# Gate values applied in other places on VectorE, and a later start for GpSimd's token mixing, in a recurrence plus two-expert-layer kernel

## What was changed

The gate multiplies leave their places in sets 0, 2 and 4. Blocks 0, 1 and 2 are multiplied in the last three steps of the second group; blocks 3, 4 and 5 in sets 1, 3 and 4 of the third group, before the additions to the second block of the set. In set 0, one of the two `most_up` reductions moves ahead of the additions to the second block, where a block's multiplies were; the other stays behind them. GpSimd's queue gets a wait ahead of `mix_tokens(0)`: it starts only when VectorE has finished the row scaling that ends step 3 of the second group (`s_rows` at 2).

```diff
@@ -893,6 +893,7 @@
             pool.wait_ge(s_lmax, 1)
             nc.gpsimd.partition_all_reduce(gmax[:], lmax[:], P, RMAX).then_inc(s_gmax, 1)
+            pool.wait_ge(s_rows, 2)
             mix_tokens(0)
             pair_lo(0)
             most_of(2)
@@ -2344,8 +2345,6 @@
                 first_tile, second_tile = tiles_within(i)
                 j, soon, ends = n // FPAIRS, g + 1, not is_fast(g + 1)
-                if weighing:
-                    weigh(2 * j)
                 if n == (1 if g == FIRST_FAST else 0):
                     most_down(soon)
@@ -2364,13 +2363,13 @@
                 fast_take(i, 0, 2 * j, g % 2, range(1, NSUB))
                 if second_tile:
                     x_lo(1, *second_tile)
-                if weighing:
-                    weigh(2 * j + 1)
+                if weighing and n == 0:
+                    most_up(soon, 0)
+                if weighing and n in (1, 3, 4):
+                    weigh({1: 3, 3: 4, 4: 5}[n])
                 fast_take(i, 1, 2 * j + 1, g % 2, range(NSUB - 1))
                 if n == 0:
-                    most_up(soon, 0)
-                if n == 0 and g == FIRST_FAST:
-                    most_up(soon, 1)
+                    most_up(soon, 1 if weighing else 0)
                 if n == (2 if g == FIRST_FAST else 1) and not ends:
                     factors(soon)
                     shares(soon)
@@ -2408,6 +2407,8 @@
                     factors(FIRST_FAST)
                 if k == STEPS - 1:
                     shares(FIRST_FAST)
+                if k >= STEPS - 3:
+                    weigh(k - (STEPS - 3))
@@ -2474,7 +2475,7 @@
             for i in range(ALL_SETS):
                 g, n = FIRST_FAST + i // SETS, i % SETS
-                fast_set(i, g, n, g == FIRST_FAST and n % FPAIRS == 0)
+                fast_set(i, g, n, g == FIRST_FAST)
```

## The computation

```python
def _moe_ref(x, w_gate, w1, w2):          # x (3072, 320), w1 (8, 320, 1024), w2 (8, 1024, 320)
    logits = x @ w_gate
    logits = logits - logits.max()
    P = np.exp(logits)
    for _ in range(8):
        P /= P.sum(1, keepdims=True) + 1e-09
        P /= P.sum(0, keepdims=True) + 1e-09
        P *= N / E
    out = np.zeros((N, D), dtype=np.float32)
    for e in range(E):
        h = np.maximum(x @ w1[e], 0.0)
        ye = h @ w2[e]
        out += P[:, e:e + 1] * ye
    return out
...
x = _moe_ref(...)      # then (3072, 320) -> (3072, 2048) -> ELU -> (3072, 320)
```

## Baseline

| | |
|---|---|
| median of 3 runs | 1995.45 us (1994.83 to 1996.29) |
| the profiled execution, its own time | 1995.54 us |
| its span from first to last instruction | 1993.7 us |
| TensorE busy | 1975.7 us, 99% of the span |
| VectorE, ScalarE, GpSimd busy | 1407.6, 995.2, 542.3 us |
| granted TensorE clock, mean | 0.999 of full speed |
| share of TensorE in the chain that ended last | 92% |
| the 24 gate multiplies of line 2271, 128x320 | 372 ns least, 380 ns median, 1521 ns most; first at 580.4 us, last at 646.4 us |

### One profiled run, no edit

The page is one execution under the profiler, slowest core; times in us unless marked ns, Lnnn a source line. Parts: engine busy times, 40 slices in busy tenths (PEclk is TensorE's granted clock), DMA queues, the critical chain, the costliest instruction groups (busy, mean ns, idle before and its releaser), DMA issues.

```text
span 1993.7 us, 37515 instructions
## 1 busy us (share of the span) xinstructions
PE 1975.7 (99%) x14936; PEld 1332.3 (67%) x14936; DVE 1407.6 (71%) x2654; ACT 995.2 (50%) x1851; POOL 542.3 (27%) x546
## 2 busy tenths in 40 slices
PE   9999999999999999999999999999999999999999
PEld 8999998788875555555555555555555555555555
DVE  7888887754757766666766666667667678877776
ACT  6777777642355444344344344444444444535443
POOL 7877777410453111021021021111110101101010
PEclk9999999999999999999999999999999999999999
DMA  8444444222120000010100000000001101010001
GB/s 126 72 73 80 81 75 71 66 81 61 32 90 1 30 30 1 30 30 1 30 24 6 30 2 29 30 1 30 30 1 30 30 1 30 1 30 1 1 27 54
DMA packets 194370, 72.20 MB, mean 36 GB/s; under 512 B 153232, under 2 KB 189584, under 8 KB 194192
## 3 DMA queue, kind: packets, MB, share of 16 engines
q1 hardware_dynamic: 194192, 69.76, 15.8%
HBM read 61.88 MB, written 7.86 MB: 35 GB/s over the span
## 4 chain that ended last, share of the span: by engine, by line
PE 92%; DVE 5%; ACT 1%; POOL 1%; issue 1%; DMA 0%; SPq 0%; DVEq 0%; ACTq 0%
PE up L1723 19%; PE up L1677 11%; PE yps L1784 9%; PE yps L1786 9%; PE yps L1785 9%; PE up L1730 7%; PE yps L1696 4%; PE yps L1698 4%; PE yps L1697 4%; PE yps L1392 3%; PE up L1407 2%; PE up L1357 2%; PE up L1392 1%; PE yps L1439 1%; PE misc L1439 1%; PE up L1415 1%
## 5 line engine op out<-in xcount | busy, mean ns | idle before, releaser
L1784 PE MATMUL yps<-w2h_top,hh_top 128*128 128x320 f16 x1344 | 401.9, 299 | 2.5 <-DVE hh_rest L2250 1.9
L1786 PE MATMUL yps<-w2h_top,hh_rest 128*128 128x320 f16 x1344 | 401.9, 299 | 0.0
L1785 PE MATMUL yps<-w2h_rest,hh_top 128*128 128x320 f16 x1344 | 401.9, 299 | 0.0
L2265 DVE SCALAR_TENSOR_TENSOR tok<-yps,share,tok 128x320 f32<-128x320 f32 x672 | 345.1, 545 | 70.5 <-PE yps L1786 68.0
L1083 ACT ACTIVATE up<-up 128x512 f32<-128x512 f32 x252 | 146.7, 582 | 333.1 <-PE up L1723 329.0
L2250 DVE SCALAR_TENSOR_TENSOR hh_rest<-hl_raw,hh_top 128x512 f16<-128x512 f32 x168 | 118.3, 704 | 137.5 <-ACT hh_top L1095 137.5
L1723 PE MATMUL up<-xl_slots,w1h_top 128*128 128x512 f16 x672 | 200.7, 380 | 0.0
L2250 DVE SCALAR_TENSOR_TENSOR hh_rest<-up,hh_top 128x512 f16<-128x512 f32 x168 | 115.3, 686 | 110.9 <-ACT hh_top L1095 110.9
L1784 PEld LDWEIGHTS yps<-w2h_top,hh_top 128*128 128x128 f16 x1344 | 131.3, 98 | 86.6 <-DVE hh_rest L2250 18.7
L1785 PEld LDWEIGHTS yps<-w2h_rest,hh_top 128*128 128x128 f16 x1344 | 131.5, 98 | 72.2
L1095 ACT ACTIVATE hh_top<-hl_raw 128x512 f16<-128x512 f32 x168 | 105.4, 627 | 140.8 <-DVE hl_raw L2257 140.7
(11 more groups left out here) (290 smaller groups left out, 4193.8 us busy)
## 6 DMA issues: line engine op xcount, KB each, us to landing
w2l_raw<-in_moe_w SPq DMA_DIRECT2D x16, 640.0 KB, 5.6
w1l_raw<-in_moe_w SPq DMA_DIRECT2D x32, 256.0 KB, 3.1
xr<-x_dram SPq DMA_DIRECT2D x12, 512.0 KB, 3.9
w1l_raw<-in_moe_w SPq DMA_DIRECT2D x32, 128.0 KB, 3.6
wp<-in_w SPq DMA_DIRECT2D x24, 160.0 KB, 3.1
rp<-in_r SPq DMA_DIRECT2D x24, 160.0 KB, 3.2
vp<-in_v SPq DMA_DIRECT2D x24, 160.0 KB, 3.6
raw<-in_a SPq DMA_DIRECT2D x24, 160.0 KB, 3.6
```

The lines of the kernel that those rows point to most:

```text
L1784: nc.tensor.matmul(o, h_top[:, tile, c], wh, start=first, stop=False)
L1785: nc.tensor.matmul(o, h_top[:, tile, c], wl, start=False, stop=False)
L1786: ins = nc.tensor.matmul(o, h_rest[:, tile, c], wh, start=False, stop=last)
L2265: nc.vector.scalar_tensor_tensor(out=acc, in0=yps[:, s, 0:DM], scalar=share[:, buf, blk * NSUB + s:blk * NSUB + s + 1], in1=acc, op0=ALU.m ...
```

## A guess before measuring

TensorE was taken to bound the kernel nearly everywhere; winning back VectorE's holdups, 1.1 + 1.7 + 0.8 = 3.6 us, takes 1995.45 to 1991.8 us, range 1990.5 to 1994.2.

## Measured

The kernel needs nearly the same time, 0.16% less.

The changed kernel takes 1992.32 us (median of 19 runs, 1991.13 to 1994.28) against 1995.2 us for the kernel before in the same series (19 runs, 1993.88 to 1996.51). The ratio is 0.9984, with a 95% interval of 0.9978 to 0.9990: 2.9 us less by the medians, between 2.0 and 4.4 us by the interval. Forecast were 3.6 us less.

A forecast was written before the change was run, and what follows sets the result against it.

The forecast's parts named there:

- TensorE bounds the kernel, and only VectorE's holdups can be won back: Whole kernel: TensorE bounds it nearly everywhere; the change wins only where VectorE holds it up, 3.6 us in sum.
- Set 0: four multiplies leave VectorE's chain, 0.8 us back: Third group, set 0: four multiplies, about 1.3 us, leave the chain, more than the 0.88 us lost; 0.8 us back.
- The moved multiplies land where VectorE idled: Idle VectorE time takes them: two to three us a step ending the second group, about two in sets 1 and 3.
- Sets 2 and 3: 1.7 of 2.26 us back: Third group: without set 2's multiplies (2.86 us beside GpSimd) most of 2.26 us lost goes, drawn-out hh_rest stays; 1.7 back.
- Second group: the stall of 1.31 us goes, 0.2 us is given back: Step 4: holding GpSimd's mixing removes TensorE's idle time; mixing falls on the next round, with slack; 1.3 less 0.2 us.
- The rival with its 1996.5 us: GpSimd's shifted work stretches next round and group-end multiplies; TensorE loses the gain plus about 1 us; slower given 0.04.

## Looking back

### Why the prediction was right, and where its terms were off

Here sets are counted from 0, and two profiles of each kernel stand behind the account, with one each of four variants: the multiplies moved without GpSimd's wait, the wait without the moved multiplies, and the changed kernel with GpSimd's subtractions for the first or for the third token pair held back. "The part that the change can touch" runs from the first product of the first group to set 5 of the third.

The main cause of the measured gain is that VectorE's gate multiplies left the two places of the third group where they stood between TensorE and the `hh_rest` tiles it waits for. With the multiplies alone moved the kernel took 0.9991 of the time before (1.7 us less by the medians), and its trace was 1.6 us shorter in the part that the change can touch; with GpSimd's wait alone it took 0.9999 (0.9990 to 1.0008), and that part was no shorter in its trace. The whole change took 0.9984 (0.9978 to 0.9990), and 0.9984 (0.9975 to 0.9993) in a second series. The forecast of 1991.8 us, 3.6 us less, was near the measured 1992.32 us, 2.9 us less, but two of its three terms were too large: 0.8, 1.7 and 1.1 us were forecast, and the traces show 0.9, 0.9 to 1.2, and 0.1 to 0.3 us, 1.9 and 2.4 us in all. That the time came out so near the forecast is thus in part luck.

- **TensorE bounds the kernel, and only VectorE's holdups can be won back.** Right. The changed kernel's TensorE is idle for 16.2 us in place of 18.0, and what follows set 5 takes 1344.3 to 1344.4 us in both.
- **Set 0: four multiplies leave VectorE's chain, 0.8 us back.** Right: the first two sets took 30.86 and 30.87 us in place of 31.75 in both profiles, 0.89 us less, down to the undisturbed pace, and TensorE's wait of 0.71 us for an `hh_rest` tile was gone.
- **The moved multiplies land where VectorE idled.** Right. They took 3.30 and 3.10 us for a block in the first profile at the end of the second group, beside GpSimd, and TensorE did not wait there in any of the five profiles that have them there.
- **Sets 2 and 3: 1.7 of 2.26 us back.** The mechanism was right, the term mis-sized: 0.9 and 1.2 us came back in two profiles. TensorE's wait behind set 2's drawn-out multiplies fell from 1.19 to 0.16 us; a wait of 0.56 us ahead of them, which they did not cause, was in the 2.26 us too and stayed, at 0.69 us in one profile and 0.38 in the other. The forecast also took the multiplies' 2.86 us as if the rest of the chain would stay as it was. GpSimd's subtractions beside set 2 drew out two `hh_rest` tiles to 1.45 and 1.57 us (1.31 and 1.57 before, 0.69 undisturbed), and once the multiplies were gone they also caught two one-column operations, at 0.99 and 1.08 us in place of 0.14 and 0.16. With the subtractions held until three tiles were done, the two sets took 25.98 us in place of 26.98.
- **Second group: the stall of 1.31 us goes, 0.2 us is given back.** This step failed: the forecast had the delayed mixing fall on the next round of the normalisation, at whose end it saw slack. The first stall did go, and 1.56 us between TensorE's products with it. But the next round was drawn out to 5.5 us two steps later (3.2 in the kernel before, 2.5 undisturbed), by the first of the nine subtractions that follow the mixing in GpSimd's queue; that cost 0.99 us, TensorE waiting 0.72 us. With the subtractions held until that round was over, the round took 2.5 us and the wait was gone. A second collision, with the mixing of the second token pair, cost 0.5 us more in the changed kernel's first profile. Net, the second group was 0.10 and 0.33 us shorter in the two pairs of profiles, not 1.1 us.
- **The rival with its 1996.5 us.** The strongest way to the other side was that GpSimd's shifted work draws out the next round and the multiplies at the group's end, for a loss of about 1 us. It named the right mechanism for the round, which took nearly all of what the wait won, not more. The multiplies were drawn out too, but TensorE did not wait for them.

The collision with the second mixing varies with the run: without the wait in GpSimd's queue TensorE lost nothing there in two of three profiles and 0.82 us in the third, and with it 0.19 to 1.07 us in all five. That the wait in GpSimd's queue makes it likelier fits these eight profiles but is not shown.

What stays open is about 1 us. The traces give 1.9 and 2.4 us for the change, the medians 2.9 and 3.6 us; the intervals begin at 2.0 and 1.4 us. The part ahead of everything that the change touches ended between 390.9 and 394.9 us over eight profiles, by an earlier or later start and by whether the granted clock fell to half after idle turns of TensorE. Both profiles of the changed kernel had the early start and the full clock, neither of the kernel before had both. That spread is more than the gap, so the gap may be chance; the runs do not settle it.

A rule that fits the collisions is in the Trainium skill, page "SBUF — State Buffer", section "SBUF: two separate sides": GpSimd and VectorE share one pair of ports that is an exclusive lock for a whole instruction, taken by a GpSimd operation, or by a VectorE operation in a two-port mode or with two inputs in SBUF (the latter only against a GpSimd operation that reads SBUF). The traces agree: `hh_rest` from an SBUF tile went from 0.69 to 1.57 us beside GpSimd, while `hh_rest` from a PSUM bank took 0.68 us beside it (at 613.50 us of the changed kernel). Reductions of `prob` took 0.35 us and reciprocals 0.20 to 0.30 us with GpSimd at work and without.

### What to carry to other kernels

When a piece of GpSimd work draws out a chain of short VectorE operations, moving it later only moves the collision: ask which chain it will run beside then, and whether TensorE's slack there covers the same stretching. When an operation is taken out of a chain that is stretched by a neighbour, do not book its stretched time as the gain, because the neighbour will stretch what moves into its place. For a gain of a tenth of a per cent, compare the traces stretch by stretch, with the stretches that the change cannot touch beside them.

### What the runs showed of the hardware

- A chain of short VectorE operations beside a train of GpSimd operations pays about 0.5 to 1 us for each operation that meets it: four of eight operations in a round grew from 0.17 to 0.36 us each to 0.71 to 1.14 us, and the round from 2.5 to 5.5 us. An operation on a single column grew from 0.16 to 1.08 us.
- The same kernel's recurrence ended at different times by run. After two idle turns of TensorE of 0.8 and 0.7 us near 377 us (or 1.5 us later, where the start was late), the granted clock fell from 2.4 to 1.2 GHz for some 3 us in one profile of the kernel before and stayed at 2.4 GHz in the other. Among four profiles of kernels with the whole change it stayed up in three and was down for about 10 us in one. With the same start, 3 us at half clock cost 1.3 us (392.25 against 390.93 us) and 10 us cost 4.0 us (394.94).
- The start-up differed by 1.3 to 1.7 us as well: the first long piece of the recurrence in the chain began at 31.6 to 31.7 us in four profiles and at 33.0 to 33.3 us in four, and where the clock stayed up the recurrence ended 1.5 to 1.7 us later with the late start.
